# Streaming the columns of every product alternately from the two halves of the moving tile

### Which function is being tuned?

```
out  = causal convolution of x (2 x 4096 x 192) over 7 tokens, softmax of weight[head] as taps
h    = out.reshape(8192, 192) @ moe_w_in          # 192 -> 2048
g    = maximum(0.01 * h, h)
x2   = g @ moe_w_out                              # 2048 -> 192
h2   = x2 @ moe2_w_in
g2   = 0 where h2 <= -1, h2 where h2 >= 1, else (h2 + 1)^2 / 4
out  = g2 @ moe2_w_out                            # 8192 x 192 float32
```

### Which lines change?

Every product of the two layers reads its moving tile through a view that takes column 0, column 256, column 1, column 257 and so on. The results land in consecutive columns, so the order of the tokens in the columns is rotated once by each product: four times by the end of the second layer. The number of products, their operands and their order stay as they were. Each of the six stores of a tile becomes two, with an addressing that puts the rows back into token order. For the last tile, the two copies from acc_main to conv_main, which precede its turn by TensorE, do the same for the columns.

```diff
--- before.py
+++ after.py
@@ -62,7 +62,7 @@
     CHUNKS = F // P
     HALF = T // 2
     TILES = B * S // T
-    STORES = D // Q
+    STORES = 2 * D // Q
     LOADS = P // Q
     assert LOADS == 2 * EDGE // Q
     PIECES = 8
@@ -73,7 +73,7 @@
 
 
     x_rows = x.rearrange("b s d -> (b s) d").rearrange("(g r) d -> r g d", r=Q)
-    out_rows = out.rearrange("(g r) d -> r g d", r=Q)
+    out_tiles = out.rearrange("(n a g h) d -> n h a g d", a=GROUPS, g=GROUPS, h=2)
     w_in_dram = (moe_w_in, moe2_w_in)
     w_out_dram = tuple(w.rearrange("(c p) d -> p c d", p=P) for w in (moe_w_out, moe2_w_out))
 
@@ -298,14 +298,22 @@
 
             return op_lo[LEAKY][c % 2] if ends(n, c) else g_lo[c % SLOTS]
 
-        def last_rows(q):
-
-            return out_rows[:, (TILES - 1) % 2 * (S // Q) + S // Q - GROUPS:2 * (S // Q), Q * q:Q * (q + 1)]
+        def rows_at(y, h):
+
+            return y[GROUPS * h:GROUPS * (h + 1), :].rearrange("a (g c) -> a g c", c=Q)
 
         def last_tokens(half):
 
             rows = out[B * S - T + half * 2 * P:B * S - T + (half + 1) * 2 * P, 0:P]
             return rows.rearrange("(j p) d -> p j d", p=P)
+
+        def columns_of(half):
+
+            return acc_main[1][:].rearrange("p (v l) -> p v l", l=GROUPS)[:, :, half * GROUPS // 2:(half + 1) * GROUPS // 2]
+
+        def tokens_of(half):
+
+            return conv_main[:].rearrange("p (l v) -> p v l", v=Q)[:, :, half * GROUPS // 2:(half + 1) * GROUPS // 2]
 
         block = ctx.enter_context(nc.Block())
 
@@ -344,14 +352,15 @@
                              ).then_inc(rows_loaded[piece % AHEAD], 16)
 
             def store(t, b, pos):
-                group = b * (S // Q) + pos * GROUPS
+                tile = b * (S // T) + pos
                 sp.wait_ge(y_main_ready, t + 1)
                 for q in range(D // Q):
                     if q == P // Q:
                         sp.wait_ge(y_edge_ready, t + 1)
                     src = y_main[Q * q:Q * (q + 1), :] if q < P // Q else y_edge[Q * q - P:Q * (q + 1) - P, :]
-                    sp.dma_start(out_rows[:, bass.ds(group, GROUPS), Q * q:Q * (q + 1)],
-                                 src.rearrange("r (g c) -> r g c", c=Q)).then_inc(stored, 16)
+                    for h in (0, 1):
+                        sp.dma_start(out_tiles[bass.ds(tile, 1), h, :, :, Q * q:Q * (q + 1)], rows_at(src, h)
+                                     ).then_inc(stored, 16)
 
             load_x_main(EVEN, 0, parts=P // Q - 1)
             load_x_edge(EVEN, 0, parts=range(2))
@@ -380,11 +389,12 @@
             store(TILES - 2, EVEN, TILES // 2 - 1)
             sp.wait_ge(y_edge_ready, TILES)
             for q in range(P // Q, D // Q):
-                sp.dma_start(last_rows(q), y_edge[Q * q - P:Q * (q + 1) - P, :].rearrange("r (g c) -> r g c", c=Q)
-                             ).then_inc(stored, 16)
+                for h in (0, 1):
+                    sp.dma_start(out_tiles[TILES - 1, h, :, :, Q * q:Q * (q + 1)],
+                                 rows_at(y_edge[Q * q - P:Q * (q + 1) - P, :], h)).then_inc(stored, 16)
             sp.wait_ge(first_tokens_ready, 1)
             sp.dma_start(last_tokens(0), y_tokens[0]).then_inc(stored, 16)
-            sp.wait_ge(stored, 16 * (STORES * TILES - LOADS + 2) + 1)
+            sp.wait_ge(stored, 16 * (STORES * TILES - 2 * (P // Q) + 2) + 1)
 
         @block.gpsimd
         def _(pool):
@@ -460,6 +470,10 @@
         @block.tensor
         def _(pe):
             top, bottom = slice(0, EDGE), slice(EDGE, P)
+
+            def in_turn(tile):
+
+                return tile.rearrange("p (a b) -> p b a", a=2)
 
             def l_piece(n, c):
 
@@ -497,13 +511,13 @@
                         pe.wait_ge((op1_ready, op2_ready)[l], t + 1)
                     if reached(k, SLOTS):
                         pe.wait_ge(g_ready, k - SLOTS + 1)
-                    nc.tensor.matmul(h[:], w_main[l][top, 0, cols], op_hi[l][b][top, :], start=True, stop=False)
+                    nc.tensor.matmul(h[:], w_main[l][top, 0, cols], in_turn(op_hi[l][b][top, :]), start=True, stop=False)
                 elif i == 1:
-                    nc.tensor.matmul(h[:], w_main[l][top, 0, cols], op_lo[l][b][top, :], start=False, stop=False)
+                    nc.tensor.matmul(h[:], w_main[l][top, 0, cols], in_turn(op_lo[l][b][top, :]), start=False, stop=False)
                 elif i == 2:
-                    nc.tensor.matmul(h[:], w_main[l][top, 1, cols], op_hi[l][b][top, :], start=False, stop=False)
+                    nc.tensor.matmul(h[:], w_main[l][top, 1, cols], in_turn(op_hi[l][b][top, :]), start=False, stop=False)
                 else:
-                    done = nc.tensor.matmul(h[:], w_edge[l][top, i - 3, cols], op_edge[l][b][top, :],
+                    done = nc.tensor.matmul(h[:], w_edge[l][top, i - 3, cols], in_turn(op_edge[l][b][top, :]),
                                             start=False, stop=False)
                 if i == last:
                     done.then_inc(hidden_top_made, 1)
@@ -515,23 +529,23 @@
                 h = hidden[c % SLOTS]
                 if i == 0:
                     pe.wait_ge(hidden_top_made, CHUNKS * n + c + 1)
-                    nc.tensor.matmul(h[:], w_main[l][bottom, 0, cols], op_hi[l][b][bottom, :], start=False, stop=False)
+                    nc.tensor.matmul(h[:], w_main[l][bottom, 0, cols], in_turn(op_hi[l][b][bottom, :]), start=False, stop=False)
                 elif i == 1:
-                    nc.tensor.matmul(h[:], w_main[l][bottom, 0, cols], op_lo[l][b][bottom, :], start=False, stop=False)
+                    nc.tensor.matmul(h[:], w_main[l][bottom, 0, cols], in_turn(op_lo[l][b][bottom, :]), start=False, stop=False)
                 elif i == 2:
-                    nc.tensor.matmul(h[:], w_main[l][bottom, 1, cols], op_hi[l][b][bottom, :], start=False, stop=False)
+                    nc.tensor.matmul(h[:], w_main[l][bottom, 1, cols], in_turn(op_hi[l][b][bottom, :]), start=False, stop=False)
                 elif i == 3:
                     last = c % 2 == 0
                     if is_number(n, 0, 1) and c == 0:
                         pe.wait_ge(op1_ready, n + 1)
-                    done = nc.tensor.matmul(h[:], w_edge[l][bottom, 0, cols], op_edge[l][b][bottom, :],
+                    done = nc.tensor.matmul(h[:], w_edge[l][bottom, 0, cols], in_turn(op_edge[l][b][bottom, :]),
                                             start=False, stop=last)
                     if last:
                         done.then_inc(hidden_ready, 1)
                 else:
                     if c == 1:
                         pe.wait_ge((op1_top_ready, op2_top_ready)[l], t + 1)
-                    nc.tensor.matmul(h[:], w_edge[l][bottom, 1, cols], op_top[l][b][bottom, :],
+                    nc.tensor.matmul(h[:], w_edge[l][bottom, 1, cols], in_turn(op_top[l][b][bottom, :]),
                                      start=False, stop=True).then_inc(hidden_ready, 1)
 
             def pair_of(job, c):
@@ -547,7 +561,7 @@
                     return
                 n, a, l, c = pair_of(job, c)
                 k = c + (i // 2 if i < 4 else (i - 4) // 3)
-                w, hi, lo = w_out[l][top, k], g_hi[k % SLOTS][top, :], g_lo[k % SLOTS][top, :]
+                w, hi, lo = w_out[l][top, k], in_turn(g_hi[k % SLOTS][top, :]), in_turn(g_lo[k % SLOTS][top, :])
                 edge, main = acc_edge[a], acc_main[a]
                 if i == 0:
                     if is_number(n, 0, 2):
@@ -582,7 +596,7 @@
                 n, a, l, c = pair_of(job, c)
                 k = c + (i // 2 if i < 4 else (i - 4) // 3)
                 last = c == CHUNKS - 2
-                w, hi, lo = w_out[l][bottom, k], g_hi[k % SLOTS][bottom, :], g_lo[k % SLOTS][bottom, :]
+                w, hi, lo = w_out[l][bottom, k], in_turn(g_hi[k % SLOTS][bottom, :]), in_turn(g_lo[k % SLOTS][bottom, :])
                 edge, main = acc_edge[a], acc_main[a]
                 if i in (0, 2):
                     if i == 0:
@@ -606,7 +620,7 @@
             def whole_edge(n, a, l, c):
 
                 last = c == CHUNKS - 1
-                w, hi, lo = w_out[l][:, c, P:2 * P], hi_of(n, c)[:], lo_of(n, c)[:]
+                w, hi, lo = w_out[l][:, c, P:2 * P], in_turn(hi_of(n, c)[:]), in_turn(lo_of(n, c)[:])
                 pe.wait_ge(g_hi_ready, CHUNKS * n + c + 1)
                 nc.tensor.matmul(acc_edge[a][:], w, hi, start=False, stop=False)
                 pe.wait_ge(g_lo_ready, CHUNKS * n + c + 1)
@@ -617,7 +631,7 @@
             def whole_main(n, a, l, c):
 
                 last = c == CHUNKS - 1
-                w, hi, lo = w_out[l][:, c], hi_of(n, c)[:], lo_of(n, c)[:]
+                w, hi, lo = w_out[l][:, c], in_turn(hi_of(n, c)[:]), in_turn(lo_of(n, c)[:])
                 pe.wait_ge(g_hi_ready, CHUNKS * n + c + 1)
                 nc.tensor.matmul(acc_main[a][:], w[:, 0:P], hi, start=False, stop=False)
```

(3 more changed lines are left out.)

### Where does the old version spend its time?

The page is one execution under the profiler, slowest core; times in us unless marked ns, Lnnn a source line. Parts: engine busy times, 40 slices in busy tenths (PEclk is TensorE's granted clock), DMA queues, the critical chain, the costliest instruction groups (busy, mean ns, idle before and its releaser), DMA issues.

```text
span 1122.2 us, 25759 instructions
## 1 busy us (share of the span) xinstructions
PE 1117.6 (100%) x9758; PEld 1102.8 (98%) x9758; DVE 897.8 (80%) x1512; ACT 799.1 (71%) x1476; POOL 53.8 (5%) x86
## 2 busy tenths in 40 slices
PE   9999999999999999999999999999999999999998
PEld 8889999999999999999999999999999999999998
DVE  7888877788778887788878888887788877888665
ACT  6878677586775857768577675866758677686786
POOL 7451000000000000000000000000000000000000
PEclk9999999999999999999999999999999999999999
DMA  6330100101001010010100101010010100100001
GB/s 143 103 76 2 27 4 2 30 2 29 2 1 30 1 30 1 3 28 1 29 1 11 21 1 30 1 15 16 1 30 1 26 6 1 30 1 15 1 1 29
DMA packets 112872, 21.95 MB, mean 20 GB/s; under 512 B 104048, under 2 KB 112752, under 8 KB 112752
## 3 DMA queue, kind: packets, MB, share of 16 engines
q1 hardware_dynamic: 110192, 19.81, 9.6%
q10 hardware_dynamic: 2560, 0.52, 0.2%
HBM read 14.02 MB, written 6.29 MB: 18 GB/s over the span
## 4 chain that ended last, share of the span: by engine, by line
PE 100%; DVE 0%; ACT 0%; issue 0%
PE hidden L506 11%; PE hidden L500 7%; PE hidden L504 7%; PE hidden L502 7%; PE acc_main L570 7%; PE acc_main L574 7%; PE acc_main L572 7%; PE acc_edge L564 7%; PE acc_edge L561 7%; PE acc_main L602 3%; PE acc_main L600 3%; PE acc_main L598 3%; PE hidden L520 3%; PE hidden L522 3%; PE hidden L518 3%; PE hidden L527 3%
## 5 line engine op out<-in xcount | busy, mean ns | idle before, releaser
L786 ACT CAST g_hi<-g 128x512 fp32r<-128x512 f32 x510 | 299.5, 618 | 267.2 <-PE acc_main L602 198.5
L1090 DVE TENSOR_TENSOR g_lo<-g,g_hi 128x512 fp32r<-128x512 f32 x510 | 335.1, 690 | 93.9 <-ACT g_hi L786 89.1
L1084 DVE SCALAR_TENSOR_TENSOR g<-hidden,pre 128x512 f32<-128x512 f32 x256 | 176.7, 690 | 101.5 <-ACT pre L774 96.1
L506 PE MATMUL hidden<-op_edge,w_edge 64*128 64x512 f32 x768 | 255.8, 386 | 0.0
L518 PE MATMUL hidden<-op_hi,w_main 64*128 64x512 f32 x512 | 197.9, 387 | 0.0
L500 PE MATMUL hidden<-op_hi,w_main 64*128 64x512 f32 x512 | 197.9, 386 | 0.0
L522 PE MATMUL hidden<-op_hi,w_main 64*128 64x512 f32 x512 | 197.9, 386 | 0.0
L527 PE MATMUL hidden<-op_edge,w_edge 64*128 64x512 f32 x512 | 197.7, 386 | 0.0
L520 PE MATMUL hidden<-op_lo,w_main 64*128 64x512 f32 x512 | 197.7, 386 | 0.0
L502 PE MATMUL hidden<-op_lo,w_main 64*128 64x512 f32 x512 | 197.7, 386 | 0.0
L504 PE MATMUL hidden<-op_hi,w_main 64*128 64x512 f32 x512 | 197.7, 386 | 0.0
(11 more groups left out here) (143 smaller groups left out, 2784.8 us busy)
## 6 DMA issues: line engine op xcount, KB each, us to landing
x_in<-in_x_dram SPq DMA_DIRECT2D x65, 64.0 KB, 2.2
out_dram<-y_main SPq DMA_DIRECT2D x60, 64.0 KB, 1.8
stage<-in_moe_w_out_dram SPq DMA_DIRECT2D x16, 192.0 KB, 2.9
x_in_edge<-in_x_dram SPq DMA_DIRECT2D x66, 32.0 KB, 1.9
stage<-in_moe_w_in_dram SPq DMA_DIRECT2D x32, 64.0 KB, 2.4
out_dram<-y_edge SPq DMA_DIRECT2D x32, 64.0 KB, 1.8
stage<-in_moe_w_in_dram SPq DMA_DIRECT2D x15, 128.0 KB, 2.4
x_in<-in_x_dram ACTq DMA_DIRECT2D x3, 64.0 KB, 3.3
```

Of the source, the lines that this page charges most:

```text
L506: done = nc.tensor.matmul(h[:], w_edge[l][top, i - 3, cols], op_edge[l][b][top, :], start=False, stop=False)
L786: nc.scalar.copy(hi_of(n, c)[:], g[c % SLOTS][:]).then_inc(g_hi_ready, 1)
L1090: nc.vector.tensor_tensor(lo_of(n, c)[:], g[c % SLOTS][:], hi_of(n, c)[:].bitcast(F32), ALU.subtract).then_inc(g_lo_ready, 1)
```

### How long did it take before?

| | before |
|---|---|
| median of 3 runs | 1123.27 us |
| profiled execution, span | 1122.2 us |
| TensorE busy | 1117.6 us, 9758 products |
| VectorE busy | 897.8 us |
| ScalarE busy | 799.1 us |
| granted TensorE clock, mean | 1.000 |
| HBM read, written | 14.02 MB, 6.29 MB |

### Did it help?

Change in run time: -4.1%.

The changed kernel takes 1077.22 us, the median of 4 runs (1076.65 to 1077.72), against 1123.16 us for the kernel before; the ratio is 0.9588, with a 95% interval of 0.9574 to 0.9601.

A forecast was written before the change was run, and what follows sets the result against it. The prediction took TensorE to bound the kernel from end to end. From 1123.3 us it took off 49 us for the products' pitch and added 0.3 us for the last copies, giving 1074 us, with a range of 1058 to 1128 us.

The forecast's parts named there:

- TensorE bounds the kernel from end to end and never waits: Whole kernel before: TensorE busy 1117.6 of 1122.2 us, no waits from 500 to 700 us; only pitch or tail moves the time.
- the forecast's sum: Whole kernel: 1123.3 - 49 + 0.3, written as 1074 us.
- The remainder of 12.8 ns a pair of products: All 4879 product pairs: 226.1 ns per pair against 213.3 ns for 512 columns, 62 us in all, blamed on the operand read.
- four fifths: Product pairs: estimated share of the remainder that alternation takes away, 10 ns for each of 4879 pairs.
- The reason given: Products' operand read: alternating between two places 1 KB apart gives more time per place, removing about four fifths of the remainder.
- The strongest way to the other side: Products' read: neighbours fetched together, alternate columns need a fetch each; pitch about 452 ns, kernel about 2220 us; slower: chance 0.40.
- 49 us for the pitch: All product pairs: alternate reading saves 4879 x 10 ns = 49 us.
- 0.3 us for the end: Kernel's end: the two copies, 0.65 us together, now read with a step and may cost 0.3 us more.
- the last stores off the path: Kernel's end: four edge stores take 1.7 us to issue, until 1119.28 us, still ahead of the store at 1119.54 us.

### Why was the prediction right?

**The cause.** The time fell by 46 us because TensorE reads its moving columns faster when it takes them alternately from two places of the tile than one after another. The pitch of a product of 512 float32r columns went from 226.67 to 215.83 ns at a granted clock of 1.00, the 2.4 GHz level, in both kernels. With nothing changed but the order of the read, in single jobs of the kernel before (a job is one layer of one tile of 512 tokens), those jobs show the same 215.83 ns and jobs with plain reads 226.67 ns; with the 12 stores of a tile and the changed copies but plain reads the kernel takes 1124.6 us, against 1123.6 us for the kernel before. Why the alternate read is faster inside TensorE or its memory is not shown.

**TensorE bounds the kernel from end to end and never waits.** This held for the kernel before, and the gain came out of TensorE's pitch; the busy times of VectorE and ScalarE stayed within 3 us. It did not hold throughout the kernel after: there about 5 us of new waits appeared, which the forecast's sum put at nothing (see the sizes below).

**The remainder of 12.8 ns a pair of products over the 213.3 ns that 512 columns take at 2.4 GHz belongs to the read, and alternation removes about 10 ns of it.** The step was right. By start times the remainder was 13.33 ns, and 10.84 ns of it went. That the share would be four fifths was an estimate with no row behind it, and that it came so close was luck. The remaining 2.50 ns are the same at 448, 480 and 512 alternate columns. The Trainium skill, in "TensorE: Matmul & The Clock Gate", section "Wait — 56ns, not 53.3ns?", has the warm start-to-start time at the columns over 2.4 GHz plus about 2.5 ns, 215.7 ns for 512. The alternate reads of this case agree with it, at 215.83 ns; the plain reads of float32r, at 226.67 ns, do not.

**The reason given, that alternating between two places 1 KB apart gives the read more time per place, was not borne out.** The distance of 1 KB is not needed: with the reads of single jobs changed, 16 bytes did the same and 8 bytes did nothing. And four places, which give each still more time, took 268 to 283 ns, slower than a plain read. The gain was forecast for a reason that the runs do not support.

**The strongest way to the other side, that neighbours are fetched together and the pitch doubles to about 452 ns, did not happen for this change.** Yet its number exists: a single stream with a step of 2 columns has a pitch of 453 ns, one with a step of 4 columns 461 ns. So the runs leave open that neighbours are fetched together and kept while the read is at the second place; what they refute is that every alternate column then needs a fetch of its own. The Trainium skill, in "SBUF — State Buffer", section "Door 1: The DMA port swizzle", has lines of 16 bytes, asks for two accesses in a row to the same line, and lets float32 step by up to 4 elements for free. By that the alternate read, which changes lines with every column, would be slow, and the step of 2 free. The measured 215.83 and 453 ns are the other way round, and they decide.

**Sizes.** The forecast was 1123.3 us, less 49 us for the pitch, plus 0.3 us for the end. That is 1074.6 us, though it was written as 1074. The pitch gave more than forecast and the rest took more. The products of the layers fill about 4864 turns of the array, 9688 half-depth products two by two and 20 of full depth, and 4864 x 10.84 ns = 52.7 us. From the first product of the layers to the last the time fell by only 1105.41 - 1057.75 = 47.66 us. So 5 us came back as new waits of TensorE. By the start times 3.3 of them lie in the first three jobs, where ScalarE and GpSimd still prepare weights beside their other work; the rest is spread over the later jobs, at most 0.34 us each, and the last products. The third job took 35.05 us after against 34.45 us before, when it should have taken 32.8 us. Its stretch, by busy time, in the kernel before, then in the kernel after, with a later job's of the kernel after below it:

```profile
core 0: us, PE busy (x) PEld busy (x) DVE busy (x) ACT busy (x) POOL busy (x), PEclk, DMA share, GB/s
78.00:110.00 32.00, 32.00 (x286) 30.68 (x284) 29.20 (x49) 27.36 (x51) 8.85 (x13) 1.00 0.07 12
...
78.00:110.00 32.00, 31.50 (x280) 25.76 (x280) 28.72 (x50) 27.19 (x50) 7.55 (x11) 1.00 0.05 9
144.00:176.00 32.00, 32.00 (x299) 27.90 (x298) 25.19 (x46) 25.73 (x46) 0.00 (x0) 1.00 0.01 1
```

VectorE is busy for 28.7 of the 32 us there, and TensorE does 280 products where the later stretch has 299, and where even the kernel before had 286. Little of this shows as idle time, because the products' modelled lengths cover it; the waits of TensorE in the kernel after name VectorE for what does:

```profile
PE acc_edge L578 <- DVE g_lo L1103: 0.3, 2, 0.2
```

That VectorE, behind ScalarE, ends the other waits too is likely, as the chain of that stretch runs through the two, but no run with less work on them was made.

**The end was the second term that was sized wrong.** The forecast was 0.3 us, from the two last copies of ScalarE that now read with a step, with the last stores off the path. From the start of these copies to the end it grew by 1.4 us (5.4 against 4.0 us). The two copies cost 0.37 us more. The four stores of the last tile's edge took 2.52 us to issue, not 1.7 us, and so held back the store behind them by half a microsecond; it then took 2.8 us to land, not 1.9 us. Against the forecast, the pitch gave 3.7 us more (52.7 against 49 us), the new waits took 5 us and the end 1.1 us more: together 2.4 us of the 2.6 us by which the result is above the sum of 1074.6 us. That the result came within 0.3% of the forecast is in part luck, as the errors of the pitch and of the waits nearly cancel.

**What stays open.** Why plain reads lose 13.33 ns in 512 columns is not settled. The price is neither fixed for each product nor proportional to the columns (about 16.4 ns at 448 columns, 16.75 ns at 480). It is not the other half of the array: a plain and an alternate product side by side keep 226.7 and 215.7 ns, and the last products, of full depth and alone in the array, show the same difference, in the kernel before and in the kernel after:

```profile
1117.53 0.39 PE L623 MATMUL acc_main<-op_hi,w_out 128*128 128x512 f32 x1
1117.75 0.39 PE L625 MATMUL acc_main<-op_lo,w_out 128*128 128x512 f32 x1
...
1069.90 0.38 PE L637 MATMUL acc_main<-op_hi,w_out 128*128 128x512 f32 x1
1070.12 0.38 PE L639 MATMUL acc_main<-op_lo,w_out 128*128 128x512 f32 x1
```

A collision of the plain moving read with the load of the next product's weights, which fewer weight columns would show, was not tried.

### What carries over to other kernels?

Where products of 512 float32r columns follow each other without a wait, compare the distance of their starts with the columns over the granted clock: 226.7 ns against 213.3 ns was here a sign that the read of the moving tile set the pace, and a view that alternates between two places at least 4 columns (16 bytes) apart brought 215.8 ns. In these runs it had to be two places and one column at each: runs of 2 columns took 333 ns and a plain step of 2 columns 453 ns. Two places 4 or 8 columns apart had the same pitch as the two halves, so where the order of the results has to be undone, a permutation within 8 columns gives the same pitch as one over the whole tile; what undoing it would cost was not measured. And a faster TensorE makes waits that were covered before: here they took back 5 of 52.7 us.

### What did the runs show of the hardware that was not expected?

- The pitch of a product depends on the order in which it reads its moving columns, from 215.83 to 461 ns for the same 512 columns, at a granted clock of 1.00.
- The two halves of the array keep pitches of their own (215.7 beside 226.7 ns).
- Runs of 64 neighbours in turn from two places 256 columns apart cost what a plain read does (226.67 ns), while runs of 32, 16, 8, 4 and 2 cost 236.7, 240.0, 243.3, 250.0 and 333.3 ns.
- Four stores of 128-byte pieces, at 32 KB each, took 2.52 us to issue (0.63 us each), where two of 64 KB had taken 0.85 us (0.43 us each).
